# Tail of an attention stage and first blocks of a two-layer MLP: key maximum on TensorE, a second key buffer, halved weight loads, new order of the side engines

## What was changed

- The maximum across partitions of the late units: TensorE transposes the partition maxima into PSUM, VectorE reduces along the free axis (`k_top`), and TensorE spreads the result back to all partitions with a matmul against the identity (`k_spread`). The GpSimd reduction stays only for earlier units.
- Late units with even `p` have their own key buffer `kbuf2`; the maxima of odd ones go to `kcol1`. Keys are loaded up to two units ahead.
- A step's weight load `W` is issued as four quarters; A11 and A21 (`load_W_top`) after P7 of the step two before, A22 and A12 after its P4. The sum S3 is made first.
- The low part of `W` is made in two pieces, so P1 waits for the first and P5 for the second.
- In layer one's blocks the low part of `O` (the second weight) is made by GpSimd, and the orders of ScalarE and VectorE are rewritten. Layer two keeps its order. The X operands of block 1 are prepared from step 4 on, in another order.

```diff
+        ktop, _ = place("ktop", [P, NP])
+        kbuf2, _ = place("kbuf2", [P, PAIR * J * D], F32, chunk(52))
...
+                self.late = pos == 4
+                self.second = self.late and p % 2 == 0
+                self.k = (xy[0:SP, p, TILE:TILE + PAIR * J * D] if first else
+                          kbuf2[0:SP, :] if self.second else kbuf[0:SP, :])
+                self.kmax = kcol1 if self.late and p % 2 else kmax1
...
+            def load_W_top(n):
+                if n == 0:
+                    sp.wait_ge(g_used, FC - 1 + GF)
+                elif n == 1:
+                    sp.wait_ge(h_ready, FIRST)
+                else:
+                    sp.wait_ge(bank_a_done, 4 * (n - 2) + 3)
+                load_W_block(n, "A11", W_top_in)
+                load_W_block(n, "A21", W_top_in)
+
             def load_W(n):
...
+                elif n > 2:
                     sp.wait_ge(bank_a_done, 4 * (n - 1))
...
+                load_W_block(n, "A22", W_in)
+                load_W_block(n, "A12", W_in)
...
+            def O_lower(n):                                     # GpSimd
+                pool.wait_ge(O_hi_done, n + 1)
+                nc.gpsimd.tensor_tensor(O_lo[n % 2][:], O_raw[n % 2][:], O_hi[n % 2][:].bitcast(F32),
+                                        ALU.subtract).then_inc(O_ready_one, 1)
...
             for n in range(NSTEP - 1):
                 sums(n + 1)
-                if n and late_unit(n):
-                    column_max(late_unit(n))
+                if layer(n) == 0:
+                    O_lower(n)
...
+            def step_of_layer_one(n):                           # ScalarE
+                take_p(n, "P1")
+                if n:
+                    finish_layer_one(n - 1)
+                take_p(n, "P5")
+                if late_unit(n - 1):
+                    take_x(late_unit(n - 1))
+                take_p(n, "P6")
...
+                W_high(n + 1, 0)
+                O_high(n)
...
+                affine(n, "C12")
+                G_high(n, "C12")
+                W_high(n + 1, 1)
+                take_p(n, "P7")
...
+                if n < 3:
+                    k_exp(late_unit(n + 1))
+                for name in x_at(n, 1):
+                    X_high(k + 1, name)
...
+                affine(n, "C22")
+                G_high(n, "C22")
+                relu21(n)
...
+                affine(n, "C11")
+                G_high(n, "C11")
...
+            def k_top(n):                                       # VectorE
+                dve.wait_ge(kmaxT_done, n.p + 1)
+                nc.vector.tensor_reduce(ktop[:, n.p:n.p + 1], n.kmaxT, AX, ALU.max).then_inc(ktop_done, 1)
...
+            def W_lower(n, part):
+                units = slice(1, 4) if part == 0 else slice(4, 8)
+                dve.wait_ge(W_hi_done, 2 * n + part + 1)
+                dve.wait_ge(S_done, 4 * n + 4)
...
+            def step_of_layer_one(n):                           # VectorE
...
+                if n:
+                    G_lower(n - 1, "C21")
+                    next_operands(n - 1)
+                if tops:
+                    k_max(tops)
+                W_lower(n + 1, 0)
+                if tops:
+                    k_top(tops)
                 sum12(n)
+                square_of(n, "C12")
...
+                if tops:
+                    k_shift(tops)
+                G_lower(n, "C12")
+                sum22(n)
+                square_of(n, "C22")
+                W_lower(n + 1, 1)
+                sum11(n)
...
+            def k_turn(n):                                      # TensorE
+                pe.wait_ge(kmax_done, n.ki - NP + 1)
+                pe.wait_ge(x_ready, Unit(2, NP - 1).xi + 1 if n.p < 2 else n.xi - 1)
+                nc.tensor.transpose(n.kmaxT, n.kmax[0:SP, :], ident[0:SP, 0:SP]).then_inc(kmaxT_done, 1)
+
+            def k_spread(n):
+                pe.wait_ge(ktop_done, max(n.p + 1, 2))
+                nc.tensor.matmul(n.kspread, ktop[:, n.p:n.p + 1].to_broadcast([P, SP]), ident[:], start=True,
+                                 stop=True).then_inc(kspread_done, 1)
...
                 if name == "P1":
-                    pe.wait_ge(W_ready, n + 1)
+                    pe.wait_ge(W_ready, 2 * n + 1)
...
+                elif name == "P5":
+                    pe.wait_ge(W_ready, 2 * n + 2)
...
+                for p in range(2):                              # in the chunks of layer one
+                    if c == 28:
+                        k_turn(late_unit(p))
+                    if c == 29:
+                        k_spread(late_unit(p))
...
                 down(n - 1, 1)
+                tops = late_unit(n + 1)
+                if tops:
+                    k_turn(tops)
                 product(n, "P3")
+                if tops:
+                    k_spread(tops)
```

More of the change, by code:

```diff
@@ L244, in __init__ @@
                 self.own = not first and (pos, p) not in START.values()
-                self.k = xy[0:SP, p, TILE:TILE + PAIR * J * D] if first else kbuf[0:SP, :]
+                self.late = pos == 4
[3 more added lines that the diff above has]
+                self.kmax = kcol1 if self.late and p % 2 else kmax1
+                self.ktop_bank = Hb[3] if p < 2 else Hb[1]
+                self.kmaxT = self.ktop_bank[:, p % 2 * SP:(p % 2 + 1) * SP]
+                self.kspread = self.ktop_bank[0:SP, TILE // 2 + p % 2 * P:TILE // 2 + (p % 2 + 1) * P]
                 start = TILE + PAIR * J * D
@@ L339, in linear_attention_moe_kernel @@
         ha_taken, sq_done, ghi_done = sem("ha_taken"), sem("sq_done"), sem("ghi_done")
+        W_top_in = [sem(f"W{i}_top_in") for i in range(2)]
         W_in, O_in = [sem(f"W{i}_in") for i in range(2)], [sem(f"O{i}_in") for i in range(2)]
         S_done = sem("S_done")
-        W_hi_done, W_ready, O_hi_done, O_ready = sem("W_hi_done"), sem("W_ready"), sem("O_hi_done"), sem("O_ready")
+        W_hi_done, W_ready, O_hi_done = sem("W_hi_done"), sem("W_ready"), sem("O_hi_done")
+        O_ready_one, O_ready_two = sem("O_ready_one"), sem("O_ready_two")
         T_done, X_hi_done, X_ready = sem("T_done"), sem("X_hi_done"), sem("X_ready")
@@ L387, in linear_attention_moe_kernel, with x_count @@
                    {3: ("B11", "T1"), 4: ("T2", "B22"), 5: ("T3", "B21"), 6: ("T4",)})
-        LATE_X = ({5: ("T1", "T3", "T2", "T4")},
-                  {6: ("B11", "T1", "T2", "B22"), 7: ("T3", "B21", "T4")},
-                  {6: ("B11", "T1", "T2"), 7: ("B22", "T3", "B21", "T4")})
+        LATE_X = ({4: ("T1", "T3"), 5: ("T2", "T4")},
+                  {4: ("B11",), 5: ("T1", "B21"), 6: ("T3", "T2"), 7: ("B22", "T4")},
+                  {4: ("B11",), 5: ("T1",), 6: ("B21", "T3", "T2"), 7: ("B22", "T4")})
+        def x_count(k, name):
+            return 7 * k + (X_LATE if k == 1 else X_USUAL).index(name) + 1
         def x_at(n, stage):
@@ L442, in load_k @@
             def load_k(n):
-                if not n.fresh:
+                if n.late and n.p == 0:
+                    sp.wait_ge(g_used, FC - 1 + 6)
+                elif n.late:
+                    sp.wait_ge(kv_done, n.ki - 1)
+                elif not n.fresh:
                     sp.wait_ge(kv_done, n.ki)
                 for h in range(PAIR):
-                    sp.dma_start(n.kh[:, h], k_u[n.ki, :, h]).then_inc(k_in, 16)
+                    sp.dma_start(n.kh[:, h], k_u[n.ki, :, h]).then_inc(k2_in if n.second else k_in, 16)
             def load_v0(n):
@@ L463, in load_wout, with load_W_block @@
                     wout_first if i == 'first' else wout_in[i], 16)
-            def load_W(n):
+            def load_W_block(n, name, landed):
+                f, half = 2 * (n % NJ) + (name in ("A21", "A22")), name in ("A12", "A22")
+                sp.dma_start(W_raw[n % 2][:, W_UNIT[name]],
+                             w_in_d[layer(n)][:, 2 * half:2 * half + 2, f * P:(f + 1) * P]).then_inc(landed[n % 2], 16)
+            def load_W_top(n):
                 if n == 0:
@@ L469, in load_W @@
                     sp.wait_ge(h_ready, FIRST)
-                elif n == 2:
+                else:
+                    sp.wait_ge(bank_a_done, 4 * (n - 2) + 3)
+                load_W_block(n, "A11", W_top_in)
+                load_W_block(n, "A21", W_top_in)
+            def load_W(n):
+                if n == 2:
                     sp.wait_ge(bank_b_done, 3)
-                else:
+                elif n > 2:
                     sp.wait_ge(bank_a_done, 4 * (n - 1))
[L474 to L478, removed]
+                load_W_block(n, "A22", W_in)
+                load_W_block(n, "A12", W_in)
             def load_O(n):
@@ L531, in _ @@
                 load_unit(Unit(2, p))
+            load_W_top(0)
             load_W(0)
             load_k(late_unit(0))
+            load_k(late_unit(1))
             load_v(late_unit(0))
             load_O(0)
+            load_W_top(1)
             load_W(1)
@@ L540, in _ @@
                 leave = j == 0 and k > 0 and BLOCKS[k - 1][0] == 1
```

(177 more changed lines are left out.)

44 lines of the change are left out of this document (19 added, 25 removed).

## The computation

```python
# q, k, v: (4, 8, 576, 64)
q_s = softmax(q, axis=-1)            # with max subtracted, + 1e-9 in the sum
k_s = softmax(k, axis=2)             # over the sequence
kv  = einsum('bhsd,bhse->bhde', k_s, v)
x   = einsum('bhsd,bhde->bhse', q_s, kv)     # -> x (2304, 512)
h = x @ w_in1;  g = s * relu(h)**2 + b;  x = g @ w_out1        # d_ff = 2048
h = x @ w_in2;  g = h * tanh(softplus(h));  out = g @ w_out2
```

## Baseline

| | us |
|---|---|
| median of 3 runs | 859.41 (858.06 to 863.68) |
| profiled execution, its own time | 858.26 |
| its span | 856.4 |
| PE busy | 821.4 (96%) |
| DVE, ACT, POOL busy | 522.2, 480.9, 156.7 |

### Its profile

One profiled execution on the slowest core, in us unless ns is written; L12 is line 12 of the kernel. 1 busy time (PEld: TensorE's weight loads), 2 busy tenths in 40 slices (PEclk: granted clock), 3 DMA queues, 4 the chain that ended last, 5 costly groups with the idle time before them and its releaser, 6 DMA issues.

```text
span 856.4 us, 11363 instructions
## 1 busy us (share of the span) xinstructions
PE 821.4 (96%) x4382; PEld 711.6 (83%) x4382; DVE 522.2 (61%) x761; ACT 480.9 (56%) x826; POOL 156.7 (18%) x191
## 2 busy tenths in 40 slices
PE   7999999999878898999999999999999999999998
PEld 5788887888767787788788898989899989998897
DVE  6887777747755557777887465453554653634433
ACT  6655334344455566676767656664655655645543
POOL 5000000010211122413241212112112121121110
PEclk9999999999989999999999999999999999999999
DMA  9922511210223222213122213112322121331212
GB/s 258 335 60 62 113 41 41 65 53 15 72 60 83 63 64 72 76 53 95 55 94 75 74 49 99 50 58 90 124 75 74 50 92 57 123 99 49 71 54 74
DMA packets 110166, 69.96 MB, mean 82 GB/s; under 512 B 47136, under 2 KB 96288, under 8 KB 110112
## 3 DMA queue, kind: packets, MB, share of 16 engines
q1 hardware_dynamic: 109152, 68.11, 27.2%
q10 hardware_dynamic: 960, 1.11, 0.5%
HBM read 64.49 MB, written 4.72 MB: 81 GB/s over the span
## 4 chain that ended last, share of the span: by engine, by line
PE 75%; DVE 5%; DMA 5%; POOL 5%; ACT 4%; issue 4%; SPq 2%; POOLq 0%; DVEq 0%; ACTq 0%
PE banks L1334 26%; PE banks L1374 24%; PE banks L1280 9%; PE banks L1298 9%; DMA W_raw<-in_moe_w_in_dram 4%; PE banks L1378 4%; PE banks L1263 1%; PE banks L1231 1%; ACT X_hi L696 1%; POOL W_raw L602 1%; POOL W_raw L600 1%; POOL W_raw L599 1%; POOL W_raw L604 1%; DMA q_raw<-in_q_dram 1%; PE banks L1244 1%
## 5 line engine op out<-in xcount | busy, mean ns | idle before, releaser
L1374 PE MATMUL banks<-O_hi,G 128*128 128x512 f32 x640 | 221.2, 393 | 2.1 <-ACT xy L822 1.2
L1334 PE MATMUL banks<-X_hi,W_hi 128*128 128x384 f32 (+1 forms) x560 | 186.4, 333 | 11.1 <-ACT cbuf L782 7.6
L1334 PE MATMUL banks<-X_hi,W 128*128 128x384 f32 (+1 forms) x560 | 183.6, 328 | 0.0
L1374 PEld LDWEIGHTS banks<-O_hi,G 128*128 128x128 f32 x640 | 120.1, 188 | 24.6 <-issue 2.7
L1119 DVE TENSOR_TENSOR hbuf<-banks,cbuf 128x384 f32<-128x384 f32 (+1 forms) x40 | 21.2, 529 | 177.9 <-PE banks L1334 177.9
L1334 PEld LDWEIGHTS banks<-X_hi,W_hi 128*128 128x128 f32 x560 | 106.6, 190 | 24.5 <-ACT cbuf L782 9.2
L1374 PE MATMUL banks<-O,G 128*128 128x512 f32 x320 | 126.1, 394 | 0.0
L599 POOL TENSOR_TENSOR W_raw<-W_raw 128x256 f32<-128x256 f32 x40 | 33.2, 830 | 462.9 <-DMA W_raw<-in_moe_w_in_dram 455.9
L1140 DVE TENSOR_TENSOR G<-hbuf,G 128x384 fp32r<-128x384 f32 (+1 forms) x160 | 84.2, 539 | 54.6 <-ACT G L814 54.4
L1334 PEld LDWEIGHTS banks<-X_hi,W 128*128 128x128 f32 x560 | 106.7, 191 | 0.0
L1334 PE MATMUL banks<-T,W_hi 128*128 128x384 f32 (+1 forms) x320 | 104.9, 328 | 0.0
(11 more groups left out here) (118 smaller groups left out, 1319.1 us busy)
## 6 DMA issues: line engine op xcount, KB each, us to landing
O_raw<-in_moe_w_out_dram SPq DMA_DIRECT2D x40, 512.0 KB, 3.6
W_raw<-in_moe_w_in_dram SPq DMA_DIRECT2D x40, 256.0 KB, 2.7
W_raw<-in_moe_w_in_dram SPq DMA_DIRECT2D x80, 128.0 KB, 2.8
out_dram<-xy SPq DMA_DIRECT2D x18, 256.0 KB, 2.6
kbuf<-in_k_dram SPq DMA_DIRECT2D x24, 144.0 KB, 3.1
g_flat<-in_v_dram SPq DMA_DIRECT2D x24, 144.0 KB, 3.3
win_raw<-in_moe_w_in_dram SPq DMA_DIRECT2D x3, 1024.0 KB, 11.5
wout_raw<-in_moe_w_out_dram SPq DMA_DIRECT2D x3, 1024.0 KB, 13.0
```

The source lines that it names most:

```text
L1334: last = nc.tensor.matmul(bank_a(n) if on_a else bank_b(n), w[:, i, :], x[:, i, :], start=(name in ("P1", "P5", "P2") and i == 0 and m == ...
L1374: last = nc.tensor.matmul(Z[i], g2[:, f, a, cols], w[:, f, :], start=(j == 0 and f == 0 and m == 0), stop=(j == NJ - 1 and f == 1 and m == ...
```

## Measured

Run time stayed within half a per cent, down by 0.39%.

The changed kernel takes 856.35 us (median of 20 runs, 852.84 to 858.09); the kernel before, in the same rounds, 859.17 us. The ratio is 0.9961, 95% interval 0.9947 to 0.9975: 0.4% faster, where 2% was forecast, and outside the forecast range. The profiled execution took 857.96 us, its span is 856.2 us.

The account below looks back on a forecast made before the run. TensorE was taken as the limit, though waiting for ScalarE, from the last attention units to the end of layer one. Savings of 12 + 5 + 4 less costs of 1 and 2 gave 18 us less: 841.5 us, between 833 and 850.

Parts of the forecast that it names:

- The late keys, 12 us of waits back: Three TensorE waits for the late keys' exp, behind the GpSimd reduction queued after the weight sums: nearly all 12.2 us saved.
- About 5 us of slow clock behind those waits back: Twelve product matmuls after each late-key wait take 3.51 us, not 1.76; 1.75 us for each of three waits should go.
- the added small matmuls: On TensorE, eight small matmuls added by the change were to cost about 1 us.
- 4 us saved in the later steps of layer one: TensorE's waits for ScalarE's emptying of the product bank, 7.6 and 3.3 us: 4 of 10.9 us counted as saved.
- fits in a step of 13 us: GpSimd's low part of O in layer one, sized at some 4.7 us, was to fit within each step.
- The way in which it could go wrong: GpSimd's long subtraction delays the sums, W's first low piece and P7's emptying: 1.3 us in 16 steps, 862 us.
- 1 to 2 us for new waits around the transposes: New waits around the transposes for the late units' maximum may cost 1 to 2 us; 2 entered the sum.
- VectorE relieved of 1.22 us a step: VectorE loses 1.22 us per step in layer one, one of the reasons given for saving part of the product-bank waits.

## Looking back

### Why the prediction was wrong

The forecast was 841.5 us, between 833 and 850; measured were 856.35 us. The main cause: in layer one's blocks GpSimd's new subtraction (the low part of the second weight, 2.4 us) runs across VectorE's square of the same step and blocks it, 2.16 us instead of 0.49, ahead of the emptying of a product bank. With that subtraction held back until the square was done, and nothing else changed, the kernel took 837.65 us, ratio 0.9718 where the changed kernel's is 0.9961. Part by part:

- **The late keys, 12 us of waits back: right.** The waits for the exp of the late keys, 12.2 us, are gone. The maximum across partitions no longer goes through GpSimd and the keys are loaded ahead. The reason given, that the reduction stands behind the weight sums, was the smaller part: in the trace before, the reduction began 5.7 to 5.9 us after these sums were done, with nothing shown on GpSimd in between, though its input was ready 0.6 us or more before their end. Which of the two changes brought the 12 us was not tried.
- **About 5 us of slow clock behind those waits back: right.** Before, the granted clock was 0.83 of full speed between 240 and 260 us, with TensorE idle for 4.4 of 20 us; now it is 1.00 there, and twelve matmuls behind a late unit take 1.96 us instead of 3.51. The forecast took the first of the three waits for all of them; twelve matmuls took 3.17 and 3.44 us behind the others, 4.8 us too much in all. By the start of each step the two together bring 16.3 us over steps 0 to 3, net of the added small matmuls (twelve, not the eight forecast); 12 + 5 - 1 = 16 were forecast.
- **4 us saved in the later steps of layer one: this failed.** 8.7 us were lost there instead. The forecast counted GpSimd's subtraction as work that "fits in a step of 13 us", at no cost, and its risk as a delay of the weight sums. It had sized it by a sum of 256 columns that took 1.17 us, itself hindered by VectorE; unhindered such a sum takes 0.74 us, and the subtraction of 1024 columns took 2.4 us and not 4.7. The Trainium skill, "GPSIMD Engine Reference", section 3.1, has 4.50 us for a two-input addition of 2048 columns; half of that is an estimate of 2.2 us, and the trace, with 2.4 us, is near it. So the size was even kinder than assumed. What failed is the step from "GpSimd has time" to "it costs nothing". The trace before gave a sign of it: the same sum of 256 columns took 0.74 us in most steps and 1.55 us where it began at 389.08 us, together with a 0.95 us VectorE subtraction of two SBUF operands. The 4 us themselves were there and more: with the subtraction held back until the square was done, the same twelve steps took 8.8 us less than in the kernel before.
- **The way in which it could go wrong was half seen.** It was to be through the sums to W's first low piece and P7's emptying. The end of that path is right, its start is not: the sums were in time, the square was not. The new orders made the block dearer but did not cost by themselves: with ScalarE emptying P7 before W's second high piece, 1.05 us of the chain, and the square still blocked, the kernel took 848.88 us (ratio 0.9849), a little under half of the gain.
- **1 to 2 us for new waits around the transposes: mis-sized, 5.0 to 7.4 us.** That much later the 40 steps begin, in the five profiled executions that have this wait. The first two late units' maxima are spread by TensorE right behind chunk 29's up product, but VectorE comes to the reduction only at 205.7 us, behind the query work and the operand sums of chunk 28. TensorE waits 4.2 us and then runs at a lower clock: 4.94 us instead of 2.75 for one down product. With the spread one chunk later the kernel took 850.67 us (ratio 0.9871).
- **VectorE relieved of 1.22 us a step: no gain by itself.** With the subtraction back on VectorE in a gap where it stands idle for 0.78 us each step, the kernel took 837.3 us, no slower than with GpSimd doing it at a good moment (837.65 us). In a bad place, behind the square of C22, it took 855.8 us.

With the subtraction held back and the spread one chunk later, both at once, the kernel took 833.03 us (ratio 0.9681), some 27 us less than the kernel before, where 18 were forecast. By the starts of the steps, 17.3 us of that come in steps 0 to 3 and 6.7 us in steps 4 to 15. So the forecast's gain was there, and more; two placements hid it.

### What to carry to other kernels

Before moving an elementwise operation to GpSimd, look at which VectorE operations with two SBUF operands will run beside it and what waits for them; let the GpSimd one start by a semaphore behind the critical one, not as soon as its data are there. Where TensorE takes a small matmul into its order on behalf of another engine, place it by the time at which that engine's own queue reaches its part, since an early place costs the wait and then the clock behind it. Read each step's start in both traces before any total: a total of -0.3 us was +7.3, -16.3 and +8.7.

### What the runs showed of the hardware

- VectorE's sum with one SBUF and one PSUM operand ran in 0.49 us beside GpSimd's two-operand subtraction, and the square with two SBUF operands, started 0.6 us after GpSimd, ended 0.34 us after it. The block lasted until GpSimd's instruction was done: 2.16 us for 0.49 us of work.
- It works the other way too: GpSimd's sum of 256 columns took 1.71 us where it began 0.1 us after VectorE's 1.22 us subtraction of two SBUF operands, against 0.74 us undisturbed; VectorE's kept its 1.22 us. Over 32 steps of three kernels, this VectorE subtraction took 1.22 or 1.23 us where it began before that sum (20 steps) and 1.76 to 1.80 us where the sum had begun first (12 steps).
- A GpSimd reduction across partitions, right behind GpSimd's elementwise sums, has a record of 0.73 us that begins 5.7 to 5.9 us after the last sum's end; in between GpSimd shows nothing (three times in the kernel before; the profile's times on GpSimd are rough).
- One wait of 4.2 us on TensorE was followed by matmuls of 512 columns that started 0.43 us apart instead of 0.23, for 5 us: the granted clock over 205 to 230 us was 0.86, a mean of its two levels, 1.2 and 2.4 GHz. In the 3 us ahead of the wait TensorE had run without a gap, at 0.23 us from start to start.
